# Softmax row sums of two units handled together, behind the copies; the next pair's transposes moved ahead; zero rows issued in the loop over pairs

## What was changed

VectorE adds EPS to the row sums of both units of a group in one `tensor_tensor` with a tile of EPS, and takes one reciprocal; both stand behind the two copies of the group before. GpSimd waits for one such step per group. TensorE transposes queries and keys of the next pair ahead of the probabilities. The two DMAs that write zeros to the output (1.5 MB each) are issued in the last two rounds of the loop over pairs, and no longer behind the weight load that follows the loop.

```diff
--- before.py
+++ after.py
@@ -123,6 +123,7 @@
         neg_max = sb("neg_max", [P, 2, 2])
         row_sum = sb("row_sum", [P, 4, 2])
         row_inv = sb("row_inv", [P, 4, 2])
+        row_eps = sb("row_eps", [P, 4])
         neg_slope = sb("neg_slope", [P, H])
         min_part = sb("min_part", [P, 2])
         credit = sb("credit", [P, 8])
@@ -470,12 +471,20 @@
                     own = slice(h * chunks, (h + 1) * chunks)
                     sp.dma_start(to[:, own], of[:, own]).then_inc(unit_loaded[slot_of(n)], 16)
 
+            def zero_rows(part):
+                if part == 0:
+                    sp.wait_ge(zeros_made, 1)
+                rows = slice(TT * part // ZERO_PARTS, TT * (part + 1) // ZERO_PARTS)
+                sp.dma_start(out.rearrange("(n p) d -> p n d", p=P)[:, rows, :],
+                             zero_row[:].unsqueeze(1).to_broadcast([P, TT // ZERO_PARTS, DM])).then_inc(rows_zeroed, 16)
+
             load_qk(0)
             load_qk(1)
             load_v(0)
             load_v(1)
 
             assert NPAIR - 1 == EARLY
+            ZERO_AT = NPAIR - 2 - ZERO_PARTS
             for p in range(-1, NPAIR - 2):
                 if p + 3 < NPAIR:
 
@@ -486,6 +495,8 @@
                     sp.wait_ge(heads_ready, QB * (p + 1))
                     load_v(p + 2)
                 load_unit(p + 1)
+                if p >= ZERO_AT:
+                    zero_rows(p - ZERO_AT)
                 if p < 0:
                     sp.dma_start(phi_sb[:], phi.rearrange("(c p) s -> p c s", p=P)).then_inc(small_loaded, 16)
                     sp.dma_start(gate_sb[:, :, 0:E], w_gate.rearrange("(c p) e -> p c e", p=P)).then_inc(small_loaded, 16)
@@ -504,11 +515,6 @@
             for n in order:
                 m = before_unit(n)
                 if n == EARLY + 1:
-                    sp.wait_ge(zeros_made, 1)
-                    for part in range(ZERO_PARTS):
-                        rows = slice(TT * part // ZERO_PARTS, TT * (part + 1) // ZERO_PARTS)
-                        sp.dma_start(out.rearrange("(n p) d -> p n d", p=P)[:, rows, :],
-                                     zero_row[:].unsqueeze(1).to_broadcast([P, TT // ZERO_PARTS, DM])).then_inc(rows_zeroed, 16)
 
                     sp.wait_ge(heads_ready, UPB * B)
                 if n == EARLY + DURING:
@@ -609,7 +615,7 @@
                 for u in range(UPB * B):
                     p, i = divmod(u, QB)
                     off = P if i == 0 else 0
-                    pool.wait_ge(inv_ready, u + 1)
+                    pool.wait_ge(inv_ready, u // 2 + 1)
                     g.tensor_tensor(prob[u % 4][:, :, off:], prob[u % 4][:, :, off:],
                                     row_inv[:, u % 4, :].unsqueeze(2).to_broadcast([P, 2, WIN - off]), ALU.mult).then_inc(probs_ready, 1)
                     if 2 <= i <= 3:
@@ -937,6 +943,7 @@
             vec = nc.vector
             vec.memset(credit[:, 0:1], 0.0).then_inc(out_bank_free, 2)
             vec.memset(zero_row[:], 0.0).then_inc(zeros_made, 1)
+            vec.memset(row_eps[:], EPS).then_inc(sums_ready, 1)
             vec.memset(credit[:, 1:2], 0.0).then_inc(y_stored, 1)
             vec.memset(credit[:, 3:4], 0.0).then_inc(all_heads_stored, 1)
 
@@ -1037,12 +1044,15 @@
                             in1=bias4[:, hp % 2 * 2 + h, n0:n0 + nb], scale=-SCALE, scalar=3.0e38,
                             op0=ALU.add, op1=ALU.min, accum_out=neg_max[:, u % 2, h:h + 1]).then_inc(logits_ready, 1)
 
-                def sums(u):
-
-                    dve.wait_ge(exps_ready, u + 1)
-                    vec.tensor_scalar(row_sum[:, u % 4, :], row_sum[:, u % 4, :], EPS, None, ALU.add).then_inc(sums_ready, 1)
-                    dve.wait_ge(sums_ready, u + 1)
-                    vec.reciprocal(row_inv[:, u % 4, :], row_sum[:, u % 4, :]).then_inc(inv_ready, 1)
+                def sums(s):
+
+                    own = slice(2 * s % 4, 2 * s % 4 + 2)
+                    dve.wait_ge(exps_ready, 2 * s + 2)
+                    dve.wait_ge(sums_ready, s + 1)
+                    vec.tensor_tensor(row_sum[:, own, :], row_sum[:, own, :], row_eps[:].rearrange("p (u h) -> p u h", u=2),
+                                      ALU.add).then_inc(sums_ready, 1)
+                    dve.wait_ge(sums_ready, s + 2)
+                    vec.reciprocal(row_inv[:, own, :], row_sum[:, own, :]).then_inc(inv_ready, 1)
 
                 def store_probT(u):
                     dve.wait_ge(probT_ready, u + 1)
@@ -1068,11 +1078,11 @@
                         vec.memset(credit[:, 4:5], 0.0)
                         for k in range(2):
                             logits(2 * s + k)
-                    for k in range(2):
-                        if s < GROUPS:
-                            sums(2 * s + k)
-                        if s >= 1:
+                    if s >= 1:
+                        for k in range(2):
                             store_probT(2 * s - 2 + k)
+                    if s < GROUPS:
+                        sums(s)
                     if j and p % B == 0 and p // B + 1 < PAIRS:
                         make_bias(2 * (p // B + 1) + j - 1)
 
@@ -1420,11 +1430,11 @@
                     if s == GROUPS + 1:
                         pe.wait_ge(logits_ready, 4 * GROUPS)
                         first_x()
+                    if 0 < s < GROUPS:
+                        transpose_next(s)
                     if s >= 2:
                         for u in (2 * s - 4, 2 * s - 3):
                             transpose_probs(u)
-                    if 0 < s < GROUPS:
-                        transpose_next(s)
                     if s < GROUPS:
                         scores(s)
                     if s == 0:
```

## The program it belongs to

```python
scores = scale * np.matmul(q, k.transpose(0, 1, 3, 2)) + bias     # (2, 8, 768, 768), masked to 96 local + 8 global keys
scores = scores - np.max(scores, axis=-1, keepdims=True)
a = np.exp(scores)
a = a / (np.sum(a, axis=-1, keepdims=True) + 1e-09)
x = np.matmul(a, v)
...
x = _moe_ref(x)       # soft mixture of 8 experts, 512 -> 1024 -> 512
out = _moe2_ref(x)    # each token to 2 of 8 experts; out starts as zeros and rows are added to it
```

## Where the time went without the edit

| what | value |
|---|---|
| median of 3 runs | 394.67 us |
| the profiled execution: its time, its span | 392.37 us, 390.5 us |
| granted TensorE clock, mean | 0.978 of full speed |
| GpSimd multiplication L613, 15 to 105 us: mean; idle before it, put down to the reciprocal L1045 | 1013 ns; 29.0 us in 38 waits |
| ScalarE exponential L797, same stretch: idle before it, put down to the logits L1035 | 27.2 us in 22 waits |
| VectorE addition of EPS L1043: mean of 46; idle before it put down to the exponential | 306 ns; 2.5 us |
| VectorE reciprocal L1045: mean of 46 | 166 ns |
| VectorE copy L1053: mean of 46 | 639 ns |
| VectorE bias of the next heads L948, in 3 of the 8 pairs | 1107 ns, 2 a pair |
| a pair with bias work, from the first exponential of one to that of the next (63.18 to 76.38 us) | 13.20 us |
| DMA rate in the slices 107 to 185 us | 381 to 400 GB/s |

### Its profile

How to read it: one execution, slowest core, us unless ns; L and a number is a source line. 1 busy time by engine, 2 the same in 40 slices (tenths; PEclk the granted TensorE clock), 3 DMA queues, 4 the chain that set the end, 5 groups by cost and what they waited for, 6 DMA issues and landing times.

```text
span 390.5 us, 8606 instructions
## 1 busy us (share of the span) xinstructions
PE 353.0 (90%) x2892; PEld 250.8 (64%) x2892; DVE 197.5 (51%) x615; ACT 168.2 (43%) x429; POOL 210.6 (54%) x422
## 2 busy tenths in 40 slices
PE   7789898898787999789899999899999999999990
PEld 6466666666554434255687777777777777777870
DVE  2899999999744111068372542623524425344210
ACT  2567586677522010125273444524525436254310
POOL 3657666576711013001646674677747667866741
PEclk9999999999999899889999999999999999999996
DMA  7999999978799999999567799776865954332432
GB/s 159 233 249 316 263 240 279 258 251 255 233 391 393 381 399 388 399 400 392 144 251 230 210 277 280 237 172 145 246 160 157 252 140 57 37 54 30 58 45 40
DMA packets 71977, 88.87 MB, mean 228 GB/s; under 512 B 41616, under 2 KB 42112, under 8 KB 71936
## 3 DMA queue, kind: packets, MB, share of 16 engines
q1 hardware_dynamic: 66448, 79.84, 62.1%
q0 software_dynamic: 5200, 8.49, 14.7%
q10 hardware_dynamic: 288, 0.00, 0.0%
HBM read 77.33 MB, written 10.99 MB: 226 GB/s over the span
## 4 chain that ended last, share of the span: by engine, by line
PE 44%; issue 15%; DVE 14%; ACT 9%; POOL 8%; DMA 7%; POOLq 1%; DVEq 1%; ACTq 0%
PE y_bank L1612 18%; PE y_bank L1615 9%; ACT arena L797 8%; DMA weight_ring<-in_moe_w 6%; DVE arena L1053 4%; DVE row_sum L1043 3%; PE h_banks L1601 3%; PE bank L1547 2%; POOL c_fetched L678 2%; POOL turn_mark L550 2%; DVE arena L948 2%; PE h_banks L1484 2%; POOL out_rows L708 2%; PE y_bank L1516 2%; PE bank L1283 2%
## 5 line engine op out<-in xcount | busy, mean ns | idle before, releaser
L1235 DVE SCALAR_TENSOR_TENSOR hT_lo<-h_banks,hT_hi 128x512 fp32r<-128x512 f32 x56 | 38.5, 689 | 109.7 <-ACT hT_hi L878 107.0
L1612 PE MATMUL y_bank<-w_hi,hT_hi 128*128 128x512 f32 x224 | 90.7, 405 | 0.5 <-ACT hT_hi L878 0.5
L1612 PE MATMUL y_bank<-w_lo,hT_hi 128*128 128x512 f32 x224 | 87.5, 390 | 0.0
L878 ACT ACTIVATE hT_hi<-h_banks 128x512 fp32r<-128x512 f32 x56 | 33.3, 597 | 98.0 <-PE y_bank L1615 53.2
L613 POOL TENSOR_TENSOR arena<-arena,row_inv 128x512 f32<-128x512 f32 (+1 forms) x48 | 48.2, 1005 | 31.7 <-DVE row_inv L1045 31.7
L550 POOL TENSOR_TENSOR turn_mark<-turn_mark 128x1 f32<-128x1 f32 x135 | 42.2, 316 | 36.7 <-DMA out_rows<-arena,add_row 18.0
L1615 PE MATMUL y_bank<-w_hi,hT_lo 128*128 128x512 f32 x224 | 59.8, 389 | 0.0
L797 ACT ACTIVATE arena<-arena,neg_max 128x256 f32<-128x256 f32 (+1 forms) x96 | 45.9, 479 | 29.5 <-DVE neg_max L1035 29.5
L708 POOL DMA_INDIRECT out_rows<-arena,add_row x28 | 45.5, 1623 | 15.1 <-issue 13.9
L1612 PEld LDWEIGHTS y_bank<-w_hi,hT_hi 128*128 128x128 f32 x224 | 43.7, 195 | 10.8 <-issue 2.7
L1615 PEld LDWEIGHTS y_bank<-w_hi,hT_lo 128*128 128x128 f32 x224 | 42.0, 188 | 8.7
(11 more groups left out here) (196 smaller groups left out, 495.5 us busy)
## 6 DMA issues: line engine op xcount, KB each, us to landing
weight_ring<-in_moe_w SPq DMA_DIRECT2D x17, 2048.0 KB, 11.1
weight_ring<-in_moe_w SPq DMA_DIRECT2D x22, 1024.0 KB, 5.6
arena<-in_moe_w SPq DMA_DIRECT2D x4, 2048.0 KB, 11.4
arena<-in_q SPq DMA_DIRECT2D x16, 192.0 KB, 6.9
arena<-in_k SPq DMA_DIRECT2D x16, 192.0 KB, 5.7
arena<-in_v SPq DMA_DIRECT2D x8, 384.0 KB, 3.9
out_rows<-zero_row SPq DMA_DIRECT2D x2, 1536.0 KB, 16.0
out_rows<-arena,add_row POOLq DMA_INDIRECT x28, 4.9
```

Of the source, the lines that this page charges most:

```text
L1235: vec.scalar_tensor_tensor(hidden_of(hT_lo, half), h_banks[half][:, :, 0:FR], 0.0, hidden_of(hT_hi, half), ALU.max, ALU.subtract).then_inc ...
L1612: mm(y_of(i), hT_hi[:, n, :], w[e % 2][:, n, :], start=(n == 0 and w is w_hi), stop=False)
```

## Measured

The edit cost 1.3% of the run time.

| | before | changed |
|---|---|---|
| median | 394.34 us (4 runs, 393.42 to 395.82) | 401.31 us (4 runs, 397.34 to 405.43) |
| ratio to before, 95% interval | | 1.0134, 1.008 to 1.0189: 3.2 to 7.5 us slower |
| profiled execution: span, mean clock | 390.5 us, 0.978 | 400.4 us, 0.966 |
| attention over (first product of the soft mixture begins) | 111.01 us | 115.92 us |
| DMA wait at the end of the soft mixture over | 161.12 us | 165.89 us |

The ratio puts the loss at 5.3 us (0.0134 x 394.34); attention accounts for 4.9 of them.

A forecast was written before the change was run, and what follows sets the result against it. Attention was taken as bound by VectorE's order and latencies between engines. Its pairs would lose 6.6 + 0.9 = 7.5 us, less 0.5 for zero rows and one for waits the pipeline takes up: 400.5 us, range 395.5 to 404.5.

The forecast's parts named there:

- The loop and its members: Attention, once per group: sums, both multiplications, transpose and copy now stand in series, because VectorE copies before the next sums.
- The size of the loop: Attention's three groups of a pair: 3.5, 5.0 and 4.0 us; a pair takes 12.5 us against 11.18.
- Two terms: In the 4.0 us group: copy 0.69 us, and some 0.25 us between engines.
- The bias work: Attention pairs with bias work: it runs beside the multiplications, some 13.5 us a pair against 13.20.
- Attention's total: All eight attention pairs: five without bias work and three with it lose 6.6 + 0.9 = 7.5 us.
- The kernel's time: Whole kernel: 400.5 us, range 395.5 to 404.5; chance of slower by over 0.5% 0.78.
- either deduction: Taken off attention's loss: 0.5 us gained from the zero rows, and one more for waits that the pipeline takes up.
- The zero rows bring next to nothing: Weight loads after attention: two merely finish earlier, the last is issued only at about 124.5 us; 0.5 us of gain.
- The moved transposes save nothing in the loop: TensorE in attention: query and key transposes moved ahead fall into its wait for the multiplications and save nothing.
- The counter-case: Attention: if multiplications did not hold copies up, 0.6 us saved in 24 groups, about 383 us; faster by over 0.5%: 0.13.

## Afterwards

### Why the prediction was right

**What made the kernel slower.** It is VectorE's order. The change made VectorE copy the transposed probabilities of both units of a group before it sums the next group. Those copies need both GpSimd multiplications, and these need the sums of their own group. So sums, two multiplications, transpose and copy run in series, once per group: 3.42, 4.85 and 3.84 us in the three groups of a pair, 12.11 us a pair where it was 11.18. Attention ends at 115.92 us and not at 111.01, 4.9 us later, and the kernel takes 1.0134 times as long, 5.3 us more. That order alone, put into the kernel before, ended attention at 117.55 us and gave a ratio of 1.0205 (with TensorE at its low clock for three stretches, which cost part of that). With the merged sum moved by one place, between the two copies, attention ended at 108.96 us and the kernel took 0.9964 of the time before.

**The loop and its members: right.** The prediction said that the sums, both multiplications, transpose and copy would stand in series. The chain of waits of the changed kernel goes through just these in a pair without bias work, and has no ScalarE between 15 and 115 us. Moving GpSimd's two window copies from between two multiplications to behind them took 0.94 us out of each pair's second group and brought the time to 391.95 us. A ring that holds both multiplications forecast this; had it not set the pace, the same copies done later would have changed nothing.

**The size of the loop: too large by 0.4 us a pair.** Predicted were 3.5, 5.0 and 4.0 us for the three groups; measured 3.42, 4.85 and 3.84. The multiplications (2.05 us for two), the transpose (0.66) and the window copies (1.01) were right. Two terms were too large by 0.08 us each: the copy was counted with its full 0.69 us, but the addition behind it starts 0.61 us after the copy starts (64.06 to 64.67), and all gaps between engines came to about 0.17 us and not 0.25. Over a pair without bias work the loss is 12.11 - 11.18 = 0.93 us and not 1.32. In a pair with bias work the prediction had 0.3 us more; the three lost 0.34, 0.26 and 0.49 us, the last with TensorE at its low clock for some 3 us. The bias work does not merely run beside the multiplications: two of them take 1.53 us and not 1.04 beside it, and going round the ring for such a pair takes 13.08 us where it takes 12.11 without.

**Attention's total: 7.5 us forecast, 4.9 measured.** The three pairs with bias work were forecast to lose 0.9 us and lost 1.09. The five without were forecast to lose 6.6 us and lost 3.85: four of them 0.92, 0.93, 1.06 and 1.25 us where 1.32 was counted, and the last pair none at all (it was 0.31 us shorter). The prediction counted the last pair like the others; it has one window copy between two multiplications and not two, and no pair behind it. How much of this each makes was not separated.

**The kernel's time: met, in part by luck.** From the 7.5 us the prediction took 0.5 for the zero rows and 1.0 for waits that the pipeline takes up, and came to 6 us of loss. The ratio gives 5.3 us, in an interval of 3.2 to 7.5, with 4.9 of attention in it: no run shows either deduction. They made up for most of what attention had been given too much. That the median, 401.31 us, lies so near the forecast of 400.5 is luck as well, as the four executions spread over 8 us.

**The zero rows bring next to nothing: right.** The prediction said that two of the weight loads would only finish earlier, since the third waits for the partial sums. Without the zero rows the stream fell to 254 GB/s in the 5 us before that gate, where it had run at 413. With the zero rows put back the wait for the last weights of the soft mixture ended at 166.06 us against 165.89: 0.2 us, which one profile of each does not tell from nothing, where 0.5 had been forecast.

**The moved transposes save nothing in the loop: right to 0.3 us.** With them put back attention ended at 116.24 us against 115.92. With VectorE's sums and copies in their old form and order, and the moved transposes and zero rows left in, attention ended at 112.04 us against 111.01, but that microsecond lies in the first group, where that run's TensorE had its low clock (0.50 at 13 to 15 us, 1.00 before); from the second group on it took 95.56 us against 95.83, so the moved transposes cost nothing that shows.

**The counter-case: right as a condition, wrong in its price.** The prediction named, as the way to a faster kernel, that the multiplications would not hold the copies up, and priced it at 0.6 us in each of 24 groups, 383 us (24 x 0.6 is 14.4, which would give 380.3). With the merged sum between the copies they hardly do, but the gain was 2.05 us of attention and a time of 393.41 us. VectorE's saved time was not the pace of the groups even then: a pair without bias work took 11.25 us where it had taken 11.18, and the profile of that run still shows 8.0 us of VectorE waiting for transposes. What sets those 11.2 us was not tested.

**What stays open.** In the profiled executions the changed kernel lost another 5.0 us after attention (9.9 in all). Some of it goes with TensorE's clock. Windows of the changed kernel just when the last weights of the soft mixture are awaited (the number after the POOL column is the granted clock):

```profile
160.00:165.00 5.00, 2.70 (x26) 0.62 (x18) 0.19 (x1) 0.38 (x1) 0.00 (x0) 0.98 1.05 390
165.00:170.00 5.00, 3.64 (x16) 0.59 (x16) 0.00 (x0) 0.35 (x2) 0.00 (x0) 0.50 1.03 406
170.00:175.00 5.00, 4.19 (x50) 3.83 (x54) 0.52 (x2) 0.30 (x2) 0.00 (x0) 0.50 1.06 392
```

The granted clock was 0.50, the level of 1.2 GHz, for 10 us, after TensorE had stood 3.10 us for weights; in the kernel before it stood 2.23 us and the same stretch (160 to 175 us) had 0.66, 0.82 and 0.84. The 24 products that build the routing tables began 6.6 us later than before (189.03 against 182.39 us), where the wait for weights had ended 4.8 us later. But executions of one and the same changed kernel had mean clocks from 0.966 to 0.979 and times from 402.12 to 397.34 us, so no run shows that the change itself brings this on. Nor is the clock settled within attention. Behind the first group, the profiles of the four kernels that have both multiplications and the window copies in the ring each show one or two stretches of some 3 us at the low clock, and those of the four others none. In the changed kernel it came after TensorE had stood 1.35 us, until 72.11 us, but a stand of 1.30 us, until 59.52, brought none. It may be the ring's doing; it is one profile of each kernel, and no run tests it. The rest of the 5.0 us, another 3 us by the end, is not traced to a cause.

### What to carry to other kernels

When a step of an in-order engine is moved behind another, ask what that other step waits for, and follow it back through the engines: if it leads to the moved step's own result of one round before, a ring is closed, and its length in series is the new least time of a round, however idle each engine is. Sum the ring from the trace, start to start rather than by full durations, before believing the saved instruction time. And find what sits inside the ring without need (here two window copies, and the second multiplication): moving them out ended attention 6.5 and 7.0 us earlier, while the 12.8 us of VectorE's busy time that the change saved were not what set the pace.

### What the runs showed of the hardware

The prediction took the short addition for granted once it was a `tensor_tensor`. In the changed kernel it takes 0.15 us. With the sum between the copies it took 0.60 or 0.61 us in 4 of 24 groups, each time beside the same GpSimd copy. The timeline of one of them, VectorE and then GpSimd:

```profile
56.84 0.61 DVE L1052 TENSOR_TENSOR row_sum<-row_sum,row_eps 128x4 f32<-128x4 f32 x1
...
57.48 0.18 DVE L1055 RECIPROCAL row_inv<-row_sum 128x4 f32<-128x4 f32 x1
```

```profile
56.82 0.60 POOL L606 COPY arena<-arena 32x512 f32<-32x512 f32 x1
```

It began 0.02 us after a GpSimd copy and ended 0.03 us after that copy's end (57.45 against 57.42), so it waited the copy out. Four elements per partition cost 0.61 us for that. The other form had the same fate: in the kernel before, the `tensor_scalar` addition of 65.29 us took 0.53 us and ended at 65.82, when the multiplication of 64.76 to 65.80 us ended. It goes the other way too: in the kernel before, GpSimd's multiplication of 66.76 us, begun 0.21 us after a VectorE bias operation of 0.93 us, took 1.61 us and not 1.04.

The Trainium skill, "SBUF — State Buffer", section "SBUF: two separate sides", says that VectorE and GpSimd share one pair of ports, held for a whole instruction by whichever starts first, and that VectorE takes part in this with an operation in a two-port mode or with two inputs in SBUF, against a GpSimd operation that reads SBUF. These rows agree with it: the form with two tensors waits as well, and the reciprocal, with one input, kept its 0.17 us beside a multiplication (with the new order alone on the kernel before it ran at 58.69 us, beside a multiplication that began at 58.67).
